# Score levels in pairs: two levels of a chunk's score matrix in one burst on TensorE, in the two halves of the score banks

**Profile.** One profiled execution on the slowest core, in us unless ns is written; L12 is line 12 of the kernel. 1 busy time (PEld: TensorE's weight loads), 2 busy tenths in 40 slices (PEclk: granted clock), 3 DMA queues, 4 the chain that ended last, 5 costly groups with the idle time before them and its releaser, 6 DMA issues.

```text
span 1844.6 us, 47216 instructions
## 1 busy us (share of the span) xinstructions
PE 1655.5 (90%) x19368; PEld 1595.2 (86%) x19368; DVE 1358.8 (74%) x2516; ACT 704.7 (38%) x1450; POOL 265.6 (14%) x287
## 2 busy tenths in 40 slices
PE   0334589989999999999999999999999999999999
PEld 0334489979999999999999999999999999999999
DVE  7888897876977877967876877877886877842221
ACT  1343344443443444343343343343343344332222
POOL 3433332321110110110110110110110110100000
PEclk9955699999999999999999999999999999999999
DMA  3665599886775676666775675666775675657766
GB/s 69 198 209 195 180 363 312 299 287 214 214 221 164 210 229 188 195 204 192 219 219 164 202 235 183 198 204 194 219 218 168 193 238 177 190 183 230 246 219 219
DMA packets 154709, 390.06 MB, mean 211 GB/s; under 512 B 17024, under 2 KB 47744, under 8 KB 152192
## 3 DMA queue, kind: packets, MB, share of 16 engines
q1 hardware_dynamic: 154496, 387.04, 66.9%
HBM read 344.51 MB, written 42.47 MB: 210 GB/s over the span
## 4 chain that ended last, share of the span: by engine, by line
PE 73%; DVE 4%; issue 2%; ACT 0%; DVEq 0%
PE ops L922 30%; PE hps L908 29%; PE sc L830 8%; PE yps L870 4%; PE sc L883 1%; DVE n_mw L582 1%; PE sc L817 1%; PE sc L845 1%; PE ops L940 0%; DVE A L665 0%; DVE turn L572 0%; DVE K L650 0%; DVE U L585 0%; DVE hid L796 0%; DVE turn L585 0%
## 5 line engine op out<-in xcount | busy, mean ns | idle before, releaser
L922 PE MATMUL ops<-wb,hid 128*128 128x384 f32 x3456 | 672.8, 341 | 3.3 <-DVE acc L747 2.7
L922 PEld LDWEIGHTS ops<-wb,hid 128*128 128x128 f32 x3456 | 597.9, 189 | 13.0 <-issue 3.6
L908 PE MATMUL hps<-xt,wa 128*128 128x384 f32 x2304 | 445.5, 336 | 6.2 <-DMA wa<-split 3.2
L908 PEld LDWEIGHTS hps<-xt,wa 128*128 128x128 f32 x2304 | 402.2, 188 | 8.7 <-DMA wa<-split 3.7
L796 DVE TENSOR_TENSOR hid<-act_t,hid 128x384 fp32r<-128x384 f32 x384 | 215.8, 562 | 220.3 <-ACT act_t L506 138.9
L830 PEld LDWEIGHTS sc<-qx,K 64*64 64x64 f32 x10752 | 192.3, 147 | 171.4 <-issue 171.0
L830 PE MATMUL sc<-qx,K 64*64 64x64 f32 x10752 | 215.8, 234 | 130.1 <-DVE A L665 49.4
L506 ACT ACTIVATE hid<-hps 128x384 fp32r<-128x384 f32 x256 | 125.2, 489 | 427.9 <-PE hps L908 427.9
L908 PE MATMUL hps<-x2t,wa 128*128 128x384 f32 x1152 | 229.0, 345 | 12.4 <-issue 11.7
L908 PEld LDWEIGHTS hps<-x2t,wa 128*128 128x128 f32 x1152 | 207.6, 194 | 16.8 <-issue 15.8
L665 DVE COPY_PREDICATED A<-masks,sc 128x512 f32<-128x512 int32 x168 | 149.4, 890 | 56.3 <-PE sc L830 56.2
(11 more groups left out here) (80 smaller groups left out, 1496.7 us busy)
## 6 DMA issues: line engine op xcount, KB each, us to landing
wa<-split SPq DMA_DIRECT2D x384, 384.0 KB, 3.7
wb<-split SPq DMA_DIRECT2D x384, 384.0 KB, 3.7
split<-w_split SPq DMA_DIRECT2D x48, 768.0 KB, 5.5
ins<-heads_in SPq DMA_DIRECT2D x48, 384.0 KB, 8.3
w_raw<-w SPq DMA_DIRECT2D x64, 192.0 KB, 4.9
vd<-values SPq DMA_DIRECT2D x24, 192.0 KB, 4.4
out<-acc SPq DMA_DIRECT2D x8, 576.0 KB, 3.4
w_raw<-w_in SPq DMA_DIRECT2D x16, 192.0 KB, 6.6
```

Of the source, the lines that this page charges most:

```text
L908: mm = pe.matmul(hps[:, j % 2, 0:TB], w[:, a, k], x[:, c, k], start=(k + a + c == 0), stop=(k == KT_ - 1 and a == 1))
L922: mm = pe.matmul(ops[:, t, 0:DM], hid[:, j % RH, a, t * C:(t + 1) * C], wb[:, j % RB, c], start=first and a + c == 0, stop=last and a == 1)
```

**Starting point.**

| | before |
|---|---|
| median of 3 runs | 1841.38 us (1836.51 to 1843.43) |
| profiled execution, own time / span | 1846.37 / 1844.6 us |
| TensorE busy, matmuls | 1655.5 us, 90% of the span |
| TensorE busy, weight loads | 1595.2 us, 86% |
| VectorE busy | 1358.8 us, 74% |
| ScalarE busy | 704.7 us, 38% |
| GpSimd busy | 265.6 us, 14% |
| TensorE busy in 655 to 845 us | 187.53 of 190 us |
| VectorE busy in 655 to 845 us | 151.70 of 190 us |
| TensorE busy in 40 to 275 us | 119.26 of 235 us |
| VectorE busy in 40 to 275 us | 203.85 of 235 us |

**Computes.**

```python
mag = np.sqrt(a_re * a_re + a_im * a_im)
scale = np.minimum(mag, 0.999) / (mag + 1e-06)
ar, ai = a_re * scale, a_im * scale
for t in range(S):                     # S = 768
    new_re = ar[t] * S_re - ai[t] * S_im
    new_im = ar[t] * S_im + ai[t] * S_re
    S_re, S_im = new_re + outer(k[t], v[t]), new_im
    y[t] = q[t] @ S_re
x = y.transpose(0, 2, 1, 3).reshape(B * S, H * D)          # 3072 x 384
p = domain_probs / (domain_probs.sum(-1, keepdims=True) + 1e-09)
x = sum(p[:, e:e + 1] * (np.maximum(x @ w1[e], 0) @ w2[e]) for e in range(4))   # 384 -> 1024 -> 384
h = x @ w_in                                               # 384 -> 2048
return np.maximum(0.01 * h, h) @ w_out                     # 2048 -> 384
```

**Modification.** Levels 1 and 2, 3 and 4, 5 and 6 are computed in one iteration of TensorE (1, 4 and 7) one behind the other, level 7 stays alone in iteration 10. Odd levels write the second half of each head pair's 128 columns of `sc`, even levels the first. The first burst of a pair waits for the merge of the level before it; the second waits for no merge, and each merge waits for its whole pair. The other engines' pieces are placed in other iterations: both k, m and q of a pair in the two iterations after its burst, k6 ahead of m6 in iteration 9, m7 in iteration 11 instead of 10, and some of the following chunk's pieces (n, d) moved.

```diff
-PE_AT = {0: ["s0"], 1: ["s1"], 3: ["s2"], 4: ["s3"], 6: ["s4"], 7: ["s5"], 9: ["s6"], 10: ["s7"],
+PE_AT = {0: ["s0"], 1: ["s1", "s2"], 4: ["s3", "s4"], 7: ["s5", "s6"], 10: ["s7"],
          12: ["t"], 13: ["y"], 14: ["u"]}
-ACT_AT = {0: ["k1"], 1: ["n1"], 2: ["x3", "n2"], 4: ["k2", "x4"], 5: ["k3", "x5", "n3"], 6: ["x6", "n4"], 7: ["k4"],
-          8: ["x7", "k5"], 10: ["k6"], 12: ["t"], 13: ["y", "+x1"], 14: ["+v", "+k0"], 15: ["s", "+x2"]}
-DVE_AT = {0: ["q1", "m0"], 1: ["k1", "m1"], 2: ["+n1"], 3: ["q2", "m2", "+n2"],
-          4: ["k2", "q3", "+n3"], 5: ["m3", "k3", "q4", "+n4"], 6: ["m4", "+n5"],
-          7: ["k4", "q5", "m5", "+n6"], 8: ["k5", "q6", "+n7", "+u0", "+u1"], 9: ["m6", "+u2", "+u3", "+u4", "+u5"],
-          10: ["k6", "m7", "+d6", "+d5", "+d4", "+d3", "+d2"], 11: ["+d1", "+d0"],
+ACT_AT = {0: ["n1"], 1: ["n2"], 2: ["x3", "k1"], 3: ["k2", "x4"], 5: ["x5", "k3", "n3"], 6: ["k4", "x6", "n4"],
+          8: ["x7", "k5"], 9: ["k6"], 12: ["t"], 13: ["y", "+x1"], 14: ["+v", "+k0"], 15: ["s", "+x2"]}
+DVE_AT = {0: ["q1", "m0", "+n1"], 1: ["+n2"], 2: ["k1", "m1", "q2"], 3: ["k2", "m2", "q3"],
+          4: ["+n3", "+n4"], 5: ["k3", "m3", "q4"], 6: ["k4", "m4", "q5", "+n5"], 7: ["+n6"],
+          8: ["k5", "m5", "q6", "+n7", "+u0", "+u1"], 9: ["k6", "m6", "+u2", "+u3", "+u4", "+u5", "+d6"],
+          10: ["+d5", "+d4", "+d3", "+d2"], 11: ["m7", "+d1", "+d0"],
           12: ["+w"], 13: ["y"], 14: ["+q0", "+k0"], 15: ["s"]}
...
-                dve.wait_ge(sc_done, n * 8 + s + 1)
+                dve.wait_ge(sc_done, n * 8 + (min(s + 1 + s % 2, 8) if s else 1))
...
-                    sc[:].rearrange("p g (a w) -> p (g a) w", w=C)[:, :, 0:C // 2]
+                    sc[:].rearrange("p g (a w) -> p (g a) w", w=C)[:, :, s % 2 * C // 2:s % 2 * C // 2 + C // 2]
...
-                pe.wait_ge(masked, n * 8 + s)
+                if s % 2:
+                    pe.wait_ge(masked, n * 8 + s)
...
-                                mm = pe.matmul(sc[o, hf, a * C:a * C + C // 2],
+                                mm = pe.matmul(sc[o, hf, a * C + s % 2 * C // 2:a * C + s % 2 * C // 2 + C // 2],
```

**Estimate beforehand.** TensorE was taken to bound the kernel where attention shares iterations with the MLPs. 1841 us, plus 20 for 21 chunks, minus 4 in the first stretch, gave 1857 us, 8 times in 10 between 1830 and 1878.

**Effect.** The kernel now needs 4.4% more time.

The kernel with the levels in pairs took 1921.01 us (median of 4 runs, 1916.11 to 1926.09), against 1841.89 us for the kernel before on the same chip: 1.0435 times as long, 95% interval 1.040 to 1.047, or some 79 us more. The range of the prediction, 1830 to 1878 us, does not hold it.

The account below looks back on a forecast made before the run.

Parts of the forecast that it names:

- what a pair saves: At three dropped burst borders a chunk on TensorE: 0.2 us each, 0.6 us a chunk, perhaps 1.2.
- the wait at level 7: On TensorE at level 7's burst, which needs merge 6: start about 0.75 us later, counted from iteration 8.
- level 7 hiding its wait: Rival: VectorE reaches merge 6 early enough; 1.0 us a chunk and 6 us of first stretch won, 1815 us; faster 0.24.
- For 21 chunks 15 to 30 us, I take 20: In chunks sharing iterations with the MLPs: 1.45 us more per chunk, 0.7 with cheaper second bursts; 20 us taken.
- 4 us saved in the first stretch: In the first stretch, where TensorE waits for merges: four round trips instead of seven save about 4 us.

**Why the prediction had the direction right and the size wrong.**

**The main cause.** The pairs bring TensorE to level 7 and to the transposes behind it sooner, but merges 6 and 7, the copies on VectorE which release them, stand in its list behind q6, the scaling of queries, and the next chunk's decay and turns, and that list hangs on iteration 8 of the MLP. With only these two merges put ahead of that work the kernel took 1874.06 us instead of 1921.01, 47 of the 79 us. The second cause is instructions that reach TensorE late: with the load of a later chunk's q, k and decay issued six iterations later as well, away from the pair of iteration 7, it took 1845.03 us, 1.001 times the kernel before (0.9991 to 1.0029). Three moves outside the pairs undo the whole loss. The shares hang on the order: with the load moved alone the kernel took 1903.41 us, so the load is worth 18 us first and 29 last, the merges 47 first and 58 last.

**Right: what a pair saves.** The forecast was 0.2 us for each dropped border, perhaps more. A pair measured 2.02 us where two bursts took 2.20, and its borders cost what one burst's did: 0.38 us a pair, or 1.1 us a chunk. It shows in chunks in which nothing waits. From level 0 to the next chunk's level 0, the same three chunks in a row in each kernel (starts in the three timelines):

| chunk | before | with the change | with merges 6 and 7 and the load moved |
|---|---|---|---|
| last MLP in it | 67.52 us | 69.86 us | 68.56 us |
| first of the next block | 67.87 us | 69.08 us | 66.40 us |
| second of the next block | 72.63 us | 76.04 us | 71.08 us |

The chunk with the last MLP does not show it, for a reason given below. From the fourth chunk's level 0 to the last chunk's the three kernels took 1396.2, 1470.0 and 1405.8 us; so with the moves these 20 chunks still take 9.6 us longer than before, and what makes up for it is the first stretch, where the fourth chunk's level 0 starts at 213.74 us instead of 222.59.

**Right: the wait at level 7.** The prediction worked out that level 7 would start 0.75 us later, counted from iteration 8, since merge 6 hangs on that iteration, and a chunk take 0.7 to 1.45 us longer. Level 7 started 10.14 us behind iteration 8's first group (781.90 to 792.04), against 9.55 (750.66 to 760.21), so 0.59 us later, with a wait of 2.18 us ahead of it; and an ordinary chunk, 69.08 against 67.87 us, is 1.2 us longer. Times 21 that is 25 us, where the prediction took 20. Moving the merges wins more than this, since the pairs' own saving shows then too (66.40 us in the table). The rival that it named, level 7 hiding its wait, did not come.

**Wrong: "For 21 chunks 15 to 30 us, I take 20", as the whole of the sum.** It asked one wait of one chunk and took the others to be free. Of the 79 us some 25 are that wait, by the estimate above; over 50 lie elsewhere. Two terms were missing.

- *TensorE's supply of instructions.* The forecast charged a pair for its matmuls only. A pair also spends some 256 instructions in 2 us, about one packet of the instruction queue. TensorE then stands still, with no releaser named, and goes on 1.2 to 1.6 us after the next packet is through. Such stops of over 0.4 us add up to 33.8 us in 14 places from 300 us on, against 2.7 us in 4 before. A stop costs more than itself. Behind the stop that ends at 931.09 us in the kernel with the change a group of nine took 3.08 us instead of 1.72; by the view of stretches of the kernel with the change (length, busy times, granted clock, DMA):

```profile
928.00:931.60 3.60, 0.86 (x5) 0.71 (x4) 1.15 (x2) 0.00 (x0) 0.00 (x0) 0.95 0.82 316
931.60:934.60 3.00, 3.00 (x11) 3.00 (x11) 1.18 (x2) 1.91 (x4) 0.00 (x0) 0.50 0.51 143
935.00:939.00 4.00, 4.00 (x25) 4.00 (x24) 3.90 (x8) 1.39 (x3) 3.56 (x6) 1.00 0.70 191
```

  After the pause the granted clock is 0.50, the level of 1.2 GHz, for about 3 us, and then 1.00 again, 2.4 GHz.
- *The chunk that starts with the last MLP.* There iterations 1 to 3 have one MLP group instead of two, so TensorE reaches the pair of levels 3 and 4 early, and the pair waited 2.3 to 2.7 us for merge 2 in most blocks, 18.4 us in seven chunks. The prediction read its slack from an ordinary chunk. In that chunk merge 2 ran from 1054.52 us for 1.28 us and the pair started at 1055.89. Moving the piece n2, a part of the next chunk's decay, out of its way brought no time (1846.53 us against 1845.03, both with the merges and the load moved): the wait fell to 1.57 us in most blocks, but stops behind the same pair grew.

**Wrong: 4 us saved in the first stretch.** The prediction counted on fewer round trips between TensorE and VectorE while the first three chunks run alone. Level 0 of the fourth chunk started 0.6 us earlier. Merges held TensorE there for longer in total (76.3 us for 49.4), in as many places. The saving was there, behind the same two merges: with these alone put ahead, the fourth chunk's level 0 started at 215.75 us, 6.8 us earlier than in the kernel before.

**What stays open.** That the stops are waits for instructions stands in the records, by a packet ahead of the end of each; why these packets come late is not shown. With the second burst of each pair put behind the next MLP group the sum of the stops was 18.0 us instead of 33.8, and with the load moved alone 12.2 us, so both bear on it. Neither settles it: with the merges and the load moved the stops were 9.5 us, and 23.8 us again when n2 was moved besides. When TensorE asks for the next packet was not tried, nor a kernel with fewer instructions in a pair. Nor were the merges and the load moved in the kernel before, so that part of what the moves won may not belong to the pairs; from 300 us on it has 9.5 us of waits ahead of level 7 and 2.7 us of stops to win back, and what its first stretch would give was not measured.

**What to carry to other kernels.**

When work is pulled together on the engine that bounds a kernel, it arrives sooner at its next semaphore; follow the engine that posts it through its whole list, in every kind of iteration, and put the piece that releases others ahead of the pieces that nobody waits for yet. Moving one such piece may only move the wait to the next one: merge 6 alone won some 10 us, within the spread of its runs, merges 6 and 7 together 47. And a dense run of small matmuls is charged for its instructions too: look for groups cut in two with no releaser and a packet of the instruction queue inside the gap, and for large loads issued just ahead of them.

**What the runs showed of the hardware that was not expected.**

TensorE can stand for 1 to 4.4 us inside a group or at its border because its next instructions are not there: at each of 14 such stops a packet of instructions was through 1.2 to 1.6 us before TensorE went on. A load of 2 x 384 KB issued some 9 us earlier bears on this: with that load issued six iterations later, on top of the early merges, the stops fell from 32.5 to 9.5 us. The Trainium skill says, in "Runtime: NRT & Kernel Launch", section "Instruction fetch mechanics", that instructions come in blocks of 16 KiB (256 instructions), that TensorE has room for 128 KiB of them and that crossing from one block to the next is mostly hidden. The trace agrees on the block (16.4 KB a packet); the room no run here shows; that the crossing is hidden holds for single bursts in the kernel before (2.7 us of stops) and not for pairs (33.8 us).
